# Separate tile buffers for q, k, v and k by token, and two weight pieces prepared during the attention rounds

**Profile.** How to read it: one execution, slowest core, us unless ns; L and a number is a source line. 1 busy time by engine, 2 the same in 40 slices (tenths; PEclk the granted TensorE clock), 3 DMA queues, 4 the chain that set the end, 5 groups by cost and what they waited for, 6 DMA issues and landing times.

```text
span 936.2 us, 13865 instructions
## 1 busy us (share of the span) xinstructions
PE 871.4 (93%) x5656; PEld 832.0 (89%) x5656; DVE 515.2 (55%) x929; ACT 261.2 (28%) x512; POOL 37.1 (4%) x34
## 2 busy tenths in 40 slices
PE   7886766689999999998999999999999999999998
PEld 6665655589999999998999999999999999988887
DVE  4863222357856757564566635577576675662220
ACT  4552122132311313131454533022121030223322
POOL 0123222200000000000000000000000000000000
PEclk9998777799999999999999999999999999999999
DMA  6944355521031310336466542002002003145431
GB/s 245 373 162 190 125 197 207 158 91 68 35 135 42 128 69 34 113 124 201 121 201 204 172 169 102 35 34 102 35 34 102 34 34 123 53 164 186 150 136 67
DMA packets 45343, 115.97 MB, mean 124 GB/s; under 512 B 3553, under 2 KB 28129, under 8 KB 40801
## 3 DMA queue, kind: packets, MB, share of 16 engines
q1 hardware_dynamic: 37600, 109.86, 33.7%
q10 hardware_dynamic: 7680, 5.24, 1.7%
HBM read 75.24 MB, written 39.85 MB: 123 GB/s over the span
## 4 chain that ended last, share of the span: by engine, by line
PE 85%; DMA 6%; DVE 4%; ACT 2%; issue 1%; ACTq 1%; DVEq 0%; SPq 0%
PE bank L553 26%; PE bank L555 26%; PE bank L554 26%; DMA chunk<-qkv 6%; PE bank L622 3%; PE bank L586 2%; PE bank L608 2%; DVE w_lo L996 1%; PE bank L639 1%; ACT fold_hi L758 1%; DVE xs_lo L996 1%; DVE fold_lo L996 0%; ACTq L831 0%; ACTq L802 0%; DVE piece_sum L1009 0%
## 5 line engine op out<-in xcount | busy, mean ns | idle before, releaser
L553 PE MATMUL bank<-xs_hi,m_hi 128*128 128x384 f32 x504 | 168.9, 335 | 2.7 <-DVE v_temp L1116 2.7
L555 PE MATMUL bank<-xs_hi,m_lo 128*128 128x384 f32 x504 | 168.4, 334 | 0.0
L554 PE MATMUL bank<-xs_lo,m_hi 128*128 128x384 f32 x504 | 168.4, 334 | 0.0
L553 PE MATMUL bank<-xs_hi,w_hi 128*128 128x384 f32 x448 | 150.7, 336 | 2.6 <-DVE xs_lo L996 1.9
L555 PE MATMUL bank<-xs_hi,w_lo 128*128 128x384 f32 x448 | 150.4, 336 | 0.0
L554 PE MATMUL bank<-xs_lo,w_hi 128*128 128x384 f32 x448 | 150.3, 336 | 0.0
L1116 DVE TENSOR_TENSOR temp<-temp,bank 128x384 f32<-128x384 f32 x152 | 83.3, 551 | 70.2 <-PE bank L555 70.0
L1116 DVE TENSOR_TENSOR h_set<-h_set,bank 128x384 f32<-128x384 f32 x140 | 77.4, 553 | 60.8 <-PE bank L555 59.8
L553 PEld LDWEIGHTS bank<-xs_hi,m_hi 128*128 128x128 f32 x504 | 94.6, 188 | 4.3 <-DVE v_temp L1116 4.3
L554 PEld LDWEIGHTS bank<-xs_lo,m_hi 128*128 128x128 f32 x504 | 94.6, 188 | 0.0
L555 PEld LDWEIGHTS bank<-xs_hi,m_lo 128*128 128x128 f32 x504 | 94.6, 188 | 0.0
(11 more groups left out here) (78 smaller groups left out, 1237.5 us busy)
## 6 DMA issues: line engine op xcount, KB each, us to landing
h_scratch<-h_set SPq DMA_DIRECT2D x56, 384.0 KB, 3.0
chunk<-qkv SPq DMA_DIRECT2D x20, 1024.0 KB, 6.9
h_raw<-h_scratch SPq DMA_DIRECT2D x32, 384.0 KB, 3.7
h_raw<-h_scratch SPq DMA_DIRECT2D x8, 1152.0 KB, 6.4
x_scratch<-x_out SPq DMA_DIRECT2D x8, 768.0 KB, 5.4
x_raw<-x_scratch SPq DMA_DIRECT2D x4, 1536.0 KB, 7.6
out<-o_sb SPq DMA_DIRECT2D x24, 256.0 KB, 2.2
fold_raw<-fold SPq DMA_DIRECT2D x7, 768.0 KB, 6.3
```

Source lines behind the costliest of these rows:

```text
L553: nc.tensor.matmul(dst, w_hi, v_hi, start=first, stop=False, skip_group_check=True)
L554: nc.tensor.matmul(dst, w_hi, v_lo, start=False, stop=False, skip_group_check=True)
L555: return nc.tensor.matmul(dst, w_lo, v_hi, start=False, stop=last, skip_group_check=True)
```

**Starting point.**

- time, median of 3 runs: 936.78 us (935.2 to 939.12)
- time of the profiled execution: 937.98 us
- its span in the profile: 936.2 us
- mean granted TensorE clock: 0.967
- busy: TensorE matmul: 871.4 us, 93%
- busy: VectorE: 515.2 us, 55%
- busy: ScalarE: 261.2 us, 28%
- busy: GpSimd: 37.1 us, 4%
- DMA: 115.97 MB, mean 124 GB/s

**Computes.**

```python
state = np.zeros((B, H, D, D), dtype=np.float32)      # B 4, H 8, S 768, D 64
for t in range(S):
    state = gamma[None, :, None, None] * state + np.einsum('bhd,bhe->bhde', k[:, :, t], v[:, :, t])
    y[:, :, t] = scale * np.einsum('bhd,bhde->bhe', q[:, :, t], state)
x = y.transpose(0, 2, 1, 3).reshape(B * S, H * D)      # 3072 x 512
x = ((x @ w1) * (x @ w2)) @ w3 @ w_out                 # w1, w2 512x1024, w3 1024x1024
h = np.maximum(np.maximum(x @ v1, x @ v2), x @ v3)     # 512x768 each
out = h @ v_out                                        # 768x512
```

**Modification.** The five chunk slots become two buffers for k, three for q, two for v and two for k by token, each 4 KB a partition and holding both sequences of a round. Each has its own loads and semaphores; the order in which they are issued and what they wait for is new, and the input is laid out on the host to suit. Of the six weight pieces prepared beside the fold, the last two are now prepared in the first six rounds, four steps a round; the raw pieces have new places and one semaphore each. One of the differences ahead of the first up projection moves behind the last round.

```diff
--- before.py
+++ after.py
@@ -155,8 +155,10 @@
         wf_stage.append(tile("wf_stage7", 100352, [D]))
 
 
-        chunk_at = [8192, 16384, 32768, 40960, 0]
-        chunk = [tile(f"chunk{i}", R + a, [4, D]) for i, a in enumerate(chunk_at)]
+        k_sb = [tile(f"k_sb{i}", R + a, [2, D]) for i, a in enumerate((0, 8192))]
+        q_sb = [tile(f"q_sb{i}", R + a, [2, D]) for i, a in enumerate((12288, 16384, 36864))]
+        v_sb = [tile(f"v_sb{i}", R + a, [2, D]) for i, a in enumerate((20480, 40960))]
+        kt_sb = [tile(f"kt_sb{i}", R + a, [2, D]) for i, a in enumerate((4096, 32768))]
         probs = [tile(f"probs{i}", R + a, [2, 2, PAIRS * P]) for i, a in enumerate((24576, 49152))]
         state = tile("state", R + 57344, [2, PAIRS, DH])
         x_out = [tile(f"x_out{i}", R + 59392 + 2048 * i, [2, 2, P]) for i in range(3)]
@@ -167,9 +169,10 @@
         fold_lo = [tile(f"fold_lo{i}", R + 61440 + 6144 * i, [FOLD_COLS], F32R) for i in range(2)]
 
 
-        raw_at = [0, 4096, 86016] * 2 + [66560, 70656] + [84992, 89088] * 4 + [84992]
+
+        raw_at = [45056, 32768, 86016, 32768, 45056, 59392] + [66560, 70656] + [84992, 89088] * 4 + [84992]
         piece_raw = [tile(f"piece_raw{i}", R + a, [4, 2 * P]) for i, a in enumerate(raw_at)]
-        sum_at = [[30720, 31744, 90112]] * 6 + [[74752, 75776, 76800]] * 2 + [[93184, 94208, 95232]] * 9
+        sum_at = [[30720, 31744, 90112]] * 4 + [[63488, 64512, 65536]] * 2 + [[74752, 75776, 76800]] * 2 + [[93184, 94208, 95232]] * 9
         piece_sum = [[tile(f"piece_sum{i}_{j}", R + a, [2 * P]) for j, a in enumerate(sum_at[i])] for i in range(17)]
         m_hi_at = [86016, 100352, 35328] + [R + 14336 * i for i in range(5)] + [49664]
         m_lo_at = [a + 7168 for a in m_hi_at[:8]] + [R + 71680]
...
@@ -230,7 +237,7 @@
         x_stored = [sem(f"x_stored{i}") for i in range(3)]
         x_loaded = sem("x_loaded")
 
-        piece_loaded = [[sem(f"piece_loaded{p}_{i}") for i in range(n)] for p, n in enumerate((3, 2, 2))]
+        piece_loaded = [sem(f"piece_loaded{p}") for p in range(17)]
         sums_made, piece_hi_done, piece_split = sem("sums_made"), sem("piece_hi_done"), sem("piece_split")
 
         wf_loaded = [sem(f"wf_loaded{i}") for i in range(2)]
@@ -308,6 +315,8 @@
         STEP_FROM = (0, 0, 3, 10, 13, 20, 22)
         GRANULE_STEPS = 5
 
+        ROUND_STEPS = 4
+
         def wait_granule(engine, g):
 
             if g % 4 == 3:
@@ -355,16 +364,20 @@
                 sp.dma_start(fold_raw[k % 3][:, :], fold[k]).then_inc(fold_loaded[k % 3], 16)
 
             def load_w12(p):
-                if p >= 3:
-                    sp.wait_ge(piece_split, PRODUCTS * (p - 2))
-                sp.dma_start(piece_raw[p][:, :, :], w12[p]).then_inc(piece_loaded[0][p % 3], 16)
-
-            def load_chunk(c):
-                i, b = c // 2, c % 2
-                g = CHUNKS * (2 * (i // CHUNKS) + b) + i % CHUNKS
-
-                parts = 4 if i % CHUNKS < CHUNKS - 1 else 3
-                sp.dma_start(chunk[c % 5][:, 0:parts], qkv[g, :, 0:parts]).then_inc(chunk_loaded[c % 5], 16)
+                sp.dma_start(piece_raw[p][:, :, :], w12[p]).then_inc(piece_loaded[p], 16)
+
+            def load_k(i):
+                sp.dma_start(k_sb[i % 2][:, :, :], qkv[i, 1]).then_inc(k_loaded[i % 2], 16)
+
+            def load_q(i):
+                sp.dma_start(q_sb[i % 3][:, :, :], qkv[i, 0]).then_inc(q_loaded[i % 3], 16)
+
+            def load_v(i):
+                sp.dma_start(v_sb[i % 2][:, :, :], qkv[i, 2]).then_inc(v_loaded[i % 2], 16)
+
+            def load_kt(turn):
+                i = CHUNKS * (turn // 5) + turn % 5
+                sp.dma_start(kt_sb[turn % 2][:, :, :], qkv[i, 3]).then_inc(kt_loaded[turn % 2], 16)
 
             load_fold(0)
             load_fold(1)
@@ -374,29 +387,46 @@
             load_fold(3)
             load_w12(2)
             load_fold(4)
+            load_k(0)
+            load_q(0)
+            load_fold(5)
+
+            sp.wait_ge(piece_split, PRODUCTS * 2)
             load_w12(3)
-            load_fold(5)
+            load_w12(4)
             sp.dma_start(table[:, :], tables).then_inc(table_loaded, 16)
-            load_w12(4)
+            load_k(1)
+            load_q(1)
             load_fold(6)
-            load_chunk(0)
-            load_chunk(1)
+            load_v(0)
+            load_kt(0)
             load_fold(7)
+            load_q(2)
+            load_v(1)
+
+            sp.wait_ge(piece_split, PRODUCTS * 4)
+            load_kt(1)
+
+            sp.wait_ge(fold_tile, K1)
             load_w12(5)
-            load_chunk(2)
-            load_chunk(3)
-
-            sp.wait_ge(piece_split, PRODUCTS * 6)
-            load_chunk(4)
+            sp.wait_ge(scores_done, 2)
+            load_k(2)
             for i in range(ROUNDS):
-                if 2 * i + 5 < 2 * ROUNDS:
-
+                cb = i % CHUNKS
+                turn = 5 * (i // CHUNKS) + cb
+                if i + 3 < ROUNDS:
+                    sp.wait_ge(scores_done, 2 * (i + 2))
+                    load_k(i + 3)
+                    if cb > 0:
+                        sp.wait_ge(inter_done, turn)
+                    load_q(i + 3)
+                if i + 2 < ROUNDS:
                     sp.wait_ge(y_done, 2 * (i + 1))
-                    if i % CHUNKS < CHUNKS - 1:
-                        sp.wait_ge(dstate_done, 5 * (i // CHUNKS) + i % CHUNKS + 1)
-                    load_chunk(2 * i + 5)
-                    if 2 * i + 6 < 2 * ROUNDS:
-                        load_chunk(2 * i + 6)
+                    if cb < CHUNKS - 1:
+                        sp.wait_ge(dstate_done, turn + 1)
+                    load_v(i + 2)
+                    if cb < CHUNKS - 1 and turn + 2 < 10:
+                        load_kt(turn + 2)
 
             def store_results(u, pair, dram):
                 b, g = pair // u.groups, pair % u.groups
...
@@ -524,12 +554,9 @@
 
         @block.gpsimd
         def _(pool):
-            def decay_k(i):
-                if i % CHUNKS == CHUNKS - 1:
-                    return
-                s = 2 * i % 5
-                pool.wait_ge(chunk_loaded[s], 16 * (2 * i // 5 + 1))
-                k = chunk[s][:, 3].rearrange("p (h d) -> p h d", h=HEADS)
+            def decay_k(turn):
+                pool.wait_ge(kt_loaded[turn % 2], 16 * (turn // 2 + 1))
+                k = kt_sb[turn % 2][:, 0].rearrange("p (h d) -> p h d", h=HEADS)
                 kdec = table[:, MASK_COLS + QDEC_COLS:MASK_COLS + QDEC_COLS + HEADS].unsqueeze(2)
                 nc.gpsimd.tensor_tensor(k, k, kdec.to_broadcast([P, HEADS, DH]), ALU.mult)\
                     .then_inc(k_decayed0, 1)
@@ -537,15 +564,15 @@
             pool.wait_ge(table_loaded, 16)
             decay_k(0)
             for i in range(ROUNDS):
-                if i % CHUNKS > 0:
+                cb = i % CHUNKS
+                if cb > 0:
                     for b in range(2):
-                        s = (2 * i + b) % 5
                         pool.wait_ge(scores_done, 2 * i + b + 1)
-                        nc.gpsimd.tensor_tensor(chunk[s][:, 0], chunk[s][:, 0],
+                        nc.gpsimd.tensor_tensor(q_sb[i % 3][:, b], q_sb[i % 3][:, b],
                                                 table[:, MASK_COLS:MASK_COLS + QDEC_COLS], ALU.mult)\
                             .then_inc(q_decayed, 1)
-                if i + 1 < ROUNDS:
-                    decay_k(i + 1)
+                if i + 1 < ROUNDS and (i + 1) % CHUNKS < CHUNKS - 1:
+                    decay_k(5 * ((i + 1) // CHUNKS) + (i + 1) % CHUNKS)
 
         @block.tensor
         def _(pe):
@@ -572,9 +599,9 @@
                     mm.then_inc(fold_used, 1)
 
             def scores(i):
+                pe.wait_ge(k_loaded[i % 2], 16 * (i // 2 + 1))
+                pe.wait_ge(q_loaded[i % 3], 16 * (i // 3 + 1))
                 for b in range(2):
-                    s = (2 * i + b) % 5
-                    pe.wait_ge(chunk_loaded[s], 16 * ((2 * i + b) // 5 + 1))
                     if i == 0:
                         pe.wait_ge(wf_copied, 2 * b + 2)
                     else:
@@ -583,8 +610,8 @@
                         cols = slice(pair * P, (pair + 1) * P)
                         for odd in range(2):
                             rows = slice(odd * DH, (odd + 1) * DH)
-                            mm = nc.tensor.matmul(bank[2 * b + odd][:, cols], chunk[s][rows, 1, cols],
-                                                  chunk[s][rows, 0, cols], start=True, stop=True)
+                            mm = nc.tensor.matmul(bank[2 * b + odd][:, cols], k_sb[i % 2][rows, b, cols],
+                                                  q_sb[i % 3][rows, b, cols], start=True, stop=True)
                     mm.then_inc(scores_done, 1)
 
             def attend(i):
...
@@ -605,14 +631,15 @@
                                 rows = slice(odd * DH, (odd + 1) * DH)
                                 for g in range(2):
```

(91 more changed lines are left out.)

**Effect.** Run time went down by 4.6%.

| | before | after |
|---|---|---|
| time, median | 936.58 us (935.2 to 939.12, 4 runs) | 893.44 us (890.74 to 896.29, 4 runs) |
| ratio | | 0.9537, 95% interval 0.9501 to 0.9573 |
| profiled execution, its span | 937.98 us, 936.2 us | 890.74 us, 888.9 us |
| mean granted TensorE clock | 0.967 | 0.990 |

The kernel is 43.1 us faster by the medians; the two profiled spans differ by 47.3 us, since the one of after is of the fastest run.

A forecast was written before the change was run, and what follows sets the result against it. It took TensorE's 7.5 us of work a round as the bound once the chunk waits go: 936.8 - 48 + 4 - 2 + 1 = 892, and 891 us with a slightly higher clock; range 879 to 906.

The forecast's parts named there:

- The wait taken away: Attention rounds: separate buffers and earlier loads remove nearly all of TensorE's wait for the chunk, minus 48 us.
- 4 us given back: Attention rounds: late decay of k, eviction and piece steps return 0.4 us a round, plus 4 us.
- some 14 us for two rounds: Attention rounds: load of k by token, its decay on ScalarE and the eviction together, close to TensorE's pace.
- The clock: Attention rounds: clock a little higher once they no longer pause, taking the sum from 892 to 891 us.
- The pieces: Fold: two fewer weight pieces save 3 us, counted as minus 2 because k and q loads precede a fold load.
- their steps in the rounds: First six rounds: the pieces add about 1 us to ScalarE and 1.4 to VectorE in each.
- The differences at the end: Differences moved to the end, behind the last round: they cost plus 1 us.
- The bandwidth: Attention rounds: transfers take 5.0 us a round, about 6.3 with second-half x stores, under TensorE's 7.5.

**Why the prediction was right, and where its terms were not.**

The main cause of the 43 us is when the loads are issued. Before, the second sequence's chunk of the round after next was asked for only when the state update had released its slot, and TensorE then stood still in ten rounds, for 4.2 us on average (42.2 in all). With the moved pieces undone and only the separate buffers kept, the kernel took 883.8 us; with the pieces moved and the slots kept, 936.4 against 938.2; and with the separate buffers kept but k and q of both sequences asked for only behind the state update, 945.5. So neither the smaller transfers nor the layout help by themselves; the early issue does.

The forecast was 891 us (879 to 906), the time 893.4. The direction, the cause and the total were right. But the two large terms of the sum were each off by 16 to 19 us, in opposite directions, so that the total came within 3 us is luck. In the two traces, which differ by 47.3 us, the gain is made up of 25.5 us of TensorE's idle time in the rounds, 17.1 of its busy time there, 3.8 in the fold and 0.8 behind the rounds. Term by term:

- **The wait taken away, 48 us, less 4 us given back, so 44.** Measured, TensorE's idle time from the end of the fold to the up projection fell from 45.1 to 19.6 us, by 25.5. The 42.2 us of waits for the chunk did go. The 48 was more than all idle time of that stretch: it came from the links of the chain, and during a link TensorE still did the first sequence's 16 score matmuls. What came back was about 17 us of idle time in place of 4 (the 19.6 that are left, less the 2.9 that had been there beside the chunk waits); its size was wrong, not its place. The prediction had named the load of k by token, the decay on ScalarE and the eviction behind it, and had added up some 14 us for two rounds, close to TensorE's pace. It then gave 0.4 us a round. After the change TensorE waited 7.7 us for evictions, 5.2 for a state update, 4.0 for a decay of q on GpSimd and 1.9 for decays of k, with a load of k by token of 5 to 8 us at the head of the chain. A third buffer for k by token, and nothing else, brought the kernel to 879.3 us and the idle time to 10.2 us, which shows that this load held about half of it.

- **The clock, 1 us.** Measured, the same matmuls of the rounds were busy for 72.9 us where they had been busy for 90.0, 17.1 less. The profile before had said it: the granted clock was between 0.66 and 0.84 in most windows of the rounds, and the state part took 1.91 us behind a pause and 1.03 where TensorE had not stopped. Granted values between 0.5 and 1.0 over a window are stretches at 1.2 and at 2.4 GHz. The kernel before with five more matmuls in each wait, whose results nobody reads, and no load moved, had a clock of 1.00 in the rounds and took 916.8 us against 938.2. Its own matmuls needed 67.2 us. So the ten waits cost 42.2 us of idle time and, by this run, 22.8 us of slower work, about 6.5 us each. The Trainium skill, in TensorE: Matmul & The Clock Gate, section What's actually happening, says that the throttled state is the default and that activity releases it; by that rule the trace agrees, with 0.81 in rounds that pause, 0.93 in rounds that pause less than half as long, and 1.00 in rounds that are filled.

- **The pieces, minus 2 us beside the fold, and their steps in the rounds counted in the 4 us given back.** The fold ended 3.8 us earlier, at 54.2 in place of 58.0 us. With the pieces moved and the old slots and loads kept it ended at 55.5, and with all six pieces beside it and the new loads at 54.7, so either half of the change alone gives most of it; but in two kernels whose fold is the same code as before it ended 1.9 us apart (58.0 and 56.1). The sign was right, and the moved pieces alone made the whole kernel 1.8 us faster, near the term's 2. How the 3.8 us divide between pieces, loads and scatter stays open. In the rounds the pieces cost more than they could save: the separate buffers without them took 883.8 us, with them 893.4. The prediction had priced the steps as work, 1 us of ScalarE and 1.4 of VectorE a round, on engines with time to spare. What cost was their place: VectorE did them ahead of the state update and waited there for ScalarE, whose own splits stood behind the decay, which waited for the late load. The timeline of after (start, length, engine, operation, idle before) shows it:

```profile
71.14 2.02 ACT L830 ACTIVATE kt_sb<-kt_sb,table 128x64 f32<-128x64 f32 x8 [5.19 <-DMA kt_sb<-qkv]
...
73.06 0.71 ACT L784 ACTIVATE w_hi<-piece_raw 128x256 fp32r<-128x256 f32 x2
73.49 1.80 DVE L1020 TENSOR_TENSOR w_lo<-piece_raw,w_hi 128x256 fp32r<-128x256 f32 x2 [5.06 <-ACT w_hi L784]
...
76.07 1.12 DVE L1091 SCALAR_TENSOR_TENSOR state<-state,table,bank 128x128 f32<-128x128 f32 x4
...
77.29 1.98 PE L634 MATMUL bank<-q_sb,state 64*64 64x128 f32 x32 [5.23 <-DVE state L1091]
```

  The matmuls that the state update reads had ended at 70.08 us; it ran at 76.07, and TensorE waited 5.23 us and then worked at half clock. With the same steps placed behind the state update and behind the eviction, the kernel took 885.1 us.

- **The differences at the end, 1 us.** This one was about right, but the total hides it. TensorE's waits for the low parts that the first up projection reads grew from 1.9 to 2.8 us, as these lines of the two pages show:

```profile
L553 PE MATMUL bank<-xs_hi,w_hi 128*128 128x384 f32 x448 | 150.7, 336 | 2.6 <-DVE xs_lo L996 1.9
```

```profile
L580 PE MATMUL bank<-xs_hi,w_hi 128*128 128x384 f32 x448 | 150.2, 335 | 3.5 <-DVE xs_lo L1020 2.8
```

  They were 2.8 us in each of the five traces of kernels that move the difference, and 0.9 to 2.0 in the three of kernels that leave it where it was. From the first matmul of the up projection to the end the time even fell, from 743.1 to 742.3 us, because that projection's 1344 matmuls were busy for 449.5 us in place of 451.4: its first 20 us had a granted clock of 1.00 in place of 0.91.

The bandwidth, which the prediction took for sufficient (5.0 to 6.3 us of transfers a round), was so in the changed kernel, at 0.75 busy over the rounds. It looks like the next limit, which no run isolated: with the third buffer the DMA share was 0.85 over the rounds and 0.96 to 1.04 in each window of 10 us between 60 and 110, one store of 128 KB took 13.5 us to land, and the eviction of the output waited for it.

**What to carry to other kernels.**

Price a repeated wait of TensorE at its idle time and at the slower work behind it: compare the same group of matmuls behind a pause and without one (here 1.91 and 1.03 us) and look at the granted clock of that stretch before writing the sum. A slot that holds several tensors is released by its last reader, so split it where the readers are far apart, and then follow the tensor that is still issued latest through every queue that it blocks. Side work that fits into an engine's idle time still costs if it stands ahead of the operation that TensorE needs next; put it behind that operation.

**What the runs showed of the hardware.**

- Matmuls whose results nobody reads made the kernel 21.3 us faster, by keeping TensorE at 2.4 GHz: own busy time in the rounds 67.2 us in place of 90.0.
- VectorE's operations on two SBUF tensors were slowed by GpSimd's. The low part of a raw piece, which reads two SBUF tensors, took 418 ns beside the fold of the kernel before and 944 ns on average in the rounds; two of them took 2.88 us in a stretch in which GpSimd was busy with four operations on q, while the masks, which read PSUM and SBUF, stayed at 0.68 us:

```profile
89.25 5.31 POOL L571 TENSOR_TENSOR q_sb<-q_sb,table 128x512 f32<-128x512 f32 x4
...
90.56 2.88 DVE L1020 TENSOR_TENSOR w_lo<-piece_raw,w_hi 128x256 fp32r<-128x256 f32 x2 [3.56 <-ACT w_hi L784]
...
96.78 0.41 DVE L1020 TENSOR_TENSOR w_lo<-piece_raw,w_hi 128x256 fp32r<-128x256 f32 x1
```

  The last line is the same operation in the same rounds while GpSimd was idle: 0.41 us.

  The Trainium skill, in GPSIMD Engine Reference, section Specifications, says that GpSimd's SBUF interfaces are shared with VectorE, with contention where VectorE's instruction has two SBUF inputs; the trace agrees, with those 944 against 418 ns. How much this is of the 9.6 us that the pieces cost in the rounds (893.4 us against 883.8 without them there) was not isolated; with the steps placed later, 1.2 us of the 9.6 remain in all.
